# Two attention products kept in transposed order from chunk 2 on, with normalization moved to GpSimd

### What does this kernel compute?

```python
C = f_stab[:, :, None, None] * C + i_stab[:, :, None, None] * np.einsum('bhd,bhe->bhde', vt, kt)
n = f_stab[:, :, None] * n + i_stab[:, :, None] * kt
h_tilde = np.einsum('bhde,bhe->bhd', C, qt)
nq = np.einsum('bhd,bhd->bh', n, qt)[:, :, None]
denom = np.maximum(np.abs(nq), 1.0)
o = 1.0 / (1.0 + np.exp(-o_gate[:, :, t]))
y[:, :, t] = o * h_tilde / denom
...
x = y.transpose(0, 2, 1, 3).reshape(B * S, H * D)    # B=2, H=8, S=768, D=40
x = ((x @ w_a) * (x @ w_b)) @ w_out                  # 320 -> 1536 -> 320
h = x @ w_in                                         # 320 -> 2048
out = np.maximum(0.01 * h, h) @ w_out2               # 2048 -> 320
```

### What was edited?

From chunk 2 on, the weighted sums are no longer transposed by TensorE. SyncE stores `yt` to DRAM and loads it back with channels 0 to 255 as two blocks of 128 partitions and channels 256 to 319 per batch on 64 partitions (`y_ch`, in the buffer of `x0`). The norm rows are sent by DMA to one row per batch and head, VectorE inverts them there, and they go by DRAM to the same channel order, repeated for the 40 channels of a head (`r_ch`, in the buffer of `yt`). GpSimd multiplies by the gate (whose input now lies in channel order), multiplies by the inverse norm, and writes the high and low parts. The queue of SyncE does this (`turn(c - 1)`) between the loads of chunk c. Chunk 3 starts at place 33 and not 35.

```diff
--- before.py
+++ after.py
@@ -56,6 +56,12 @@
+FIRST_T = 2
+ROUND = 2 * B * L
+
+
+
+
@@ -84,7 +90,7 @@
-START = {1: 13, 2: 24, 3: 35, 4: 47, 5: 56}
+START = {1: 13, 2: 24, 3: 33, 4: 47, 5: 56}
 STEP_AT = (0, 1, 2, 3, 4, 5, 6, 8)
 GATES_PARTS_AT = (0, 2, 4)
@@ -129,6 +135,8 @@
 def build(nc, gates0_d, gates_row_d, gates_ch_d, qk_d, tok_d, o_d, w1_d, w2_d, out_d):
     a_scratch = nc.dram_tensor("a_scratch", (LATER, BH, L), F32, kind="Internal").ap()
     e_scratch = nc.dram_tensor("e_scratch", (LATER, BH, L), F32, kind="Internal").ap()
+    y_scratch = nc.dram_tensor("y_scratch", (NCH - FIRST_T, DM, B, L), F32, kind="Internal").ap()
+    r_scratch = nc.dram_tensor("r_scratch", (NCH - FIRST_T, DM, B, L), F32, kind="Internal").ap()
     ctx = ExitStack()
     with ctx:
@@ -234,6 +242,8 @@
         den = sb(att, "den", [P, H])
         den_neg = sb(att, "den_neg", [P, H])
         rden = sb(att, "rden", [P, H])
+        norm = sb(att, "norm_by_head", [P, L])
+        norm_neg = sb(att, "norm_negated", [P, L])
         att.close()
         gates0_in = sem("gates0_in")
@@ -242,6 +252,14 @@
         qk_in = [sem(f"qk_in{p}") for p in range(2)]
         qk0_in = [sem(f"qk0_in{p}") for p in range(2)]
         v_in = sem("v_in")
+        norm_in = sem("norm_in")
+        y_out_done = sem("y_out_done")
+        y_in = sem("y_in")
+        r_out = sem("r_out")
+        r_in = sem("r_in")
+        y_gated = sem("y_gated")
+        y_divided = sem("y_divided")
+        half_split = sem("half_split")
         k_in = sem("k_in")
         o_in = sem("o_in")
         m_in = sem("m_in")
@@ -439,6 +457,14 @@
             heads = slice(HU * j, HU * (j + 1))
             engine.dma_start(qk[half(b), 0, :, heads], qk_d[0, half(b), :, heads]).then_inc(qk0_in[j], 16)
+        def by_channel(buf):
+
+            return buf[:, 0:ROUND], [buf[half(b, HALF), ROUND:ROUND + L] for b in range(B)]
+
+        y_ch = x0[:].rearrange("p b d -> p (b d)")
+        r_ch = yt[:].rearrange("p b n -> p (b n)")[:, 0:B * DM]
+        o_ch = ogate[:].rearrange("p b h d -> p (b h d)")
+
         def load_v(engine, c):
             engine.dma_start(tok[:, BH * D:TOKW], tok_d[c, :, BH * D:TOKW]).then_inc(v_in, 16)
@@ -456,7 +482,7 @@
                 if p == 0:
                     sp.wait_ge(xs_ready, x0_parts(NCH))
-                    sp.wait_ge(x0_ready, 2 * NCH)
+                    sp.wait_ge(x0_ready, 2 * FIRST_T)
                 else:
                     sp.wait_ge(p2_done, TILES1 - NT1 + min((p * PAIRW - 1) // W1C + 1, NT1))
                 sp.dma_start(pair_f[p][:, 0:2 * AW].rearrange("p (k n) -> p k n", k=2)[:, :, 0:4 * P],
@@ -480,13 +506,13 @@
             def load_a(c):
                 if c >= 2:
-                    sp.wait_ge(y_ready, 2 * (c - 1))
+                    sp.wait_ge(yt_copied, 2 * (c - 1))
                 sp.dma_start(wexp[:, c % 2], a_scratch[c - 1:c].to_broadcast([P, BH, L])).then_inc(abc_in[c % 2], 16)
             def load_e(c):
-                sp.wait_ge(y_ready, 2 * c)
+                sp.wait_ge(yt_copied, 2 * c)
                 for b, rows in enumerate((HALF, D)):
                     sp.dma_start(qdec[half(b, rows)],
                                  e_scratch[c - 1:c, H * b:H * (b + 1)].to_broadcast([rows, H, L])).then_inc(eab_in, 16)
@@ -503,8 +529,44 @@
                     load_k(c)
             def load_o(c):
-                sp.wait_ge(x0_ready, 2 * c)
-                sp.dma_start(ogate[:], o_d[:, c]).then_inc(o_in, 16)
+                if c <= FIRST_T:
+                    sp.wait_ge(x0_ready, 2 * c)
+                else:
+                    sp.wait_ge(y_gated, c - FIRST_T)
+                sp.dma_start(o_ch, o_d[:, c]).then_inc(o_in, 16)
+
+            def load_by_channel(buf, src, done):
+                main, last = by_channel(buf)
+                sp.dma_start(main.rearrange("p (k n) -> p k n", k=2),
+                             src[0:2 * P].rearrange("(k p) b t -> p k (b t)", p=P)).then_inc(done, 16)
+                for b in range(B):
+                    sp.dma_start(last[b], src[2 * P:DM, b]).then_inc(done, 16)
+
+            def turn(c):
+
+                k = c - FIRST_T
+                sp.wait_ge(yt_copied, 2 * c + 2)
+                for b in range(B):
+                    for odd in range(2):
+                        row = HALF * odd + D
+                        sp.dma_start(norm[H * b + odd:H * (b + 1):2], yt[row:row + 1, b]).then_inc(norm_in, 16)
+                by_head = y_scratch[k].rearrange("(x o d) b t -> o b d x t", o=2, x=HU)
+                for b in range(B):
+                    for odd in range(2):
+                        sp.dma_start(by_head[odd, b], yt[half(odd), b].rearrange("p (x t) -> p x t",
+                                                                                 t=L)).then_inc(y_out_done, 16)
+                sp.wait_ge(y_out_done, 4 * 16 * (k + 1))
+                if k:
+                    sp.wait_ge(xs_ready, x0_parts(c))
+                load_by_channel(y_ch, y_scratch[k], y_in)
+                sp.wait_ge(den_done, 4 * B * FIRST_T + 3 * (k + 1))
+                sp.wait_ge(norm_in, 4 * 16 * (k + 1))
+                by_head = r_scratch[k].rearrange("(h d) b t -> b h d t", d=D)
+                for b in range(B):
+                    sp.dma_start(by_head[b], norm[H * b:H * (b + 1)].unsqueeze(1).to_broadcast([H, D, L])
+                                 ).then_inc(r_out, 16)
+                sp.wait_ge(r_out, 2 * 16 * (k + 1))
+                load_by_channel(r_ch, r_scratch[k], r_in)
             sp.dma_start(gates0[:], gates0_d).then_inc(gates0_in, 16)
@@ -548,10 +610,13 @@
                     sp.wait_ge(qdec_ready, c - 2)
                 load_qk(c)
                 load_e(c)
+                if c > FIRST_T:
+                    turn(c - 1)
                 load_o(c)
                 load_tok(c)
                 if c + 1 < NCH:
                     load_a(c + 1)
+            turn(NCH - 1)
             load_w2(0)
             load_ops(0)
             load_w2(1)
@@ -606,6 +671,39 @@
                                         ea_state[0:TWO, c - 1].unsqueeze(2).to_broadcast([TWO, H, DV]),
                                         ALU.mult).then_inc(sdec_ready, 1)
+            def gate_sums(c):
+                pool.wait_ge(y_in, 3 * 16 * (c - FIRST_T + 1))
+                pool.wait_ge(o_inverted, 2 * c)
+                nc.gpsimd.tensor_tensor(y_ch, y_ch, o_ch, ALU.mult).then_inc(y_gated, 1)
+
+            def x0_by_channel(c):
+                k = c - FIRST_T
+                pool.wait_ge(r_in, 3 * 16 * (k + 1))
+                pool.wait_ge(y_gated, k + 1)
+                nc.gpsimd.tensor_tensor(y_ch, y_ch, r_ch, ALU.mult).then_inc(y_divided, 1)
+                main, last = by_channel(y_ch)
+                main = main.rearrange("p (k t) -> p k t", t=CT)
+                cols = chunk_cols(c)
+                pool.wait_ge(y_divided, k + 1)
+                nc.gpsimd.tensor_scalar(xs[:, 0:2, cols], main, 1.0, 1.0, ALU.mult, ALU.mult).then_inc(xh_done, 1)
+
+                places = [(xs[half(b, HALF), 2, c * CT + b * L:c * CT + (b + 1) * L],
+                           xs[half(1 - b, HALF), 2, c * CT + b * L:c * CT + (b + 1) * L]) for b in range(B)]
+
+                pool.wait_ge(xh_done, x0_parts(c) + 1)
+                nc.gpsimd.tensor_scalar(places[0][0], last[0], 1.0, 1.0, ALU.mult, ALU.mult).then_inc(half_split, 1)
+                pool.wait_ge(half_split, 2 * k + 1)
+                nc.gpsimd.tensor_scalar(places[1][0], last[1], 1.0, 1.0, ALU.mult, ALU.mult).then_inc(xh_done, 1)
+                pool.wait_ge(xh_done, x0_parts(c) + 2)
+                nc.gpsimd.tensor_tensor(xs[:, 3:5, cols], main, xs[:, 0:2, cols].bitcast(F32),
+                                        ALU.subtract).then_inc(xs_ready, 1)
+                (high0, low0), (high1, low1) = places
+                pool.wait_ge(xs_ready, x0_parts(c) + 1)
+                nc.gpsimd.tensor_tensor(low0, last[0], high0.bitcast(F32), ALU.subtract).then_inc(half_split, 1)
+                pool.wait_ge(half_split, 2 * k + 2)
+                nc.gpsimd.tensor_tensor(low1, last[1], high1.bitcast(F32), ALU.subtract).then_inc(xs_ready, 1)
+                pool.wait_ge(xs_ready, x0_parts(c) + 2)
+
             def w1_low(j):
                 pool.wait_ge(w_high, j + 1)
                 nc.gpsimd.tensor_tensor(w1_part(j, 1, 0, W1L), w1_raw(j, W1L), w1_part(j, 0, 0, W1L).bitcast(F32),
@@ -684,12 +782,22 @@
                 w1_low(j)
             k_decayed(1)
             for c in range(2, NCH):
+                if c > FIRST_T:
+                    gate_sums(c - 1)
+
+                if c == SPANS1[-1][0]:
+                    x0_by_channel(c - 1)
                 for n in range(4):
                     mask(c, n)
                 q_decayed(c)
                 if c < NCH - 1:
                     state_decayed(c)
+                if c > FIRST_T and c != SPANS1[-1][0]:
+                    x0_by_channel(c - 1)
```

(50 more changed lines are left out.)

### What does the profiler show before the change?

The page is one execution under the profiler, slowest core; times in us unless marked ns, Lnnn a source line. Parts: engine busy times, 40 slices in busy tenths (PEclk is TensorE's granted clock), DMA queues, the critical chain, the costliest instruction groups (busy, mean ns, idle before and its releaser), DMA issues.

```text
span 426.0 us, 8342 instructions
## 1 busy us (share of the span) xinstructions
PE 420.0 (99%) x3231; PEld 386.2 (91%) x3231; DVE 224.8 (53%) x427; ACT 195.2 (46%) x408; POOL 178.8 (42%) x139
## 2 busy tenths in 40 slices
PE   8899999999999999999999999999999999999997
PEld 6799999999888788888888889999999999999997
DVE  5653757567465364223245584765455444555443
ACT  5679474543635331223233335554353444544343
POOL 1898924150601300299458787798029300000000
PEclk9999999999999999999999999999999999999999
DMA  7999237262422100500152244000050000000001
GB/s 209 387 336 377 87 77 256 72 263 72 180 82 72 32 2 3 167 13 2 34 173 77 72 146 160 2 1 2 2 160 2 2 1 2 32 32 2 2 1 63
DMA packets 14249, 38.90 MB, mean 91 GB/s; under 512 B 1770, under 2 KB 3754, under 8 KB 12930
## 3 DMA queue, kind: packets, MB, share of 16 engines
q1 hardware_dynamic: 13598, 37.21, 25.3%
q10 hardware_dynamic: 612, 1.16, 1.1%
HBM read 33.13 MB, written 2.05 MB: 83 GB/s over the span
## 4 chain that ended last, share of the span: by engine, by line
PE 96%; DMA 1%; DVE 1%; ACTq 0%; ACT 0%; issue 0%; POOL 0%; DVEq 0%; POOLq 0%
PE banks L1352 32%; PE banks L1432 20%; PE banks L1385 19%; PE banks L1412 16%; PE banks L1222 3%; PE banks L1259 2%; DMA qk_buf<-qk 1%; PE banks L1248 1%; PE banks L1268 1%; PE banks L1234 1%; PE banks L1278 1%; ACTq L440 0%; ACT y_transposed L739 0%; DVE weights L936 0%; DVE x L975 0%
## 5 line engine op out<-in xcount | busy, mean ns | idle before, releaser
L1352 PE MATMUL banks<-x_parts,w_slots 128*128 128x256 f32 (+1 forms) x768 | 142.7, 339 | 0.2
L1352 PEld LDWEIGHTS banks<-x_parts,w_slots 128*128 128x128 f32 x768 | 119.0, 189 | 16.5 <-issue 0.6
L1385 PE MATMUL banks<-x_parts,w_parts 128*128 128x256 f32 x672 | 92.4, 283 | 0.0
L1385 PEld LDWEIGHTS banks<-x_parts,w_parts 128*128 128x128 f32 x672 | 87.6, 191 | 0.5 <-ACT m_copy L833 0.2
L1432 PE MATMUL banks<-w_parts,hidden_high 128*128 128x320 f32 x348 | 78.8, 310 | 0.0
L1068 DVE TENSOR_TENSOR banks<-banks,a_copy 128x256 f32<-128x256 f32 (+1 forms) x48 | 27.0, 563 | 76.8 <-PE banks L1352 67.4
L842 ACT ACTIVATE hidden_high<-banks 128x512 fp32r<-128x512 f32 x48 | 28.7, 598 | 80.5 <-DVE banks L1132 43.2
L1412 PE MATMUL banks<-hidden_high,w_slots 128*128 128x256 f32 (+1 forms) x240 | 64.3, 342 | 0.0
L1432 PEld LDWEIGHTS banks<-w_parts,hidden_high 128*128 128x128 f32 x348 | 57.0, 189 | 0.0
L1432 PE MATMUL banks<-w_parts,hidden_low 128*128 128x320 f32 x180 | 55.6, 309 | 0.0
L812 ACT ACTIVATE hidden_high<-banks 128x256 fp32r<-128x256 f32 (+1 forms) x48 | 23.5, 490 | 68.2 <-DVE banks L1068 66.5
(11 more groups left out here) (134 smaller groups left out, 484.6 us busy)
## 6 DMA issues: line engine op xcount, KB each, us to landing
w_raw<-w SPq DMA_DIRECT2D x12, 576.0 KB, 6.5
qk_buf<-qk SPq DMA_DIRECT2D x5, 1024.0 KB, 8.7
weights<-a_scratch SPq DMA_DIRECT2D x5, 1024.0 KB, 7.0
w_raw<-w SPq DMA_DIRECT2D x8, 512.0 KB, 3.8
w_raw<-w SPq DMA_DIRECT2D x7, 320.0 KB, 4.2
tok_buf<-tok SPq DMA_DIRECT2D x5, 336.0 KB, 2.9
tok_buf<-tok SPq DMA_DIRECT2D x5, 320.0 KB, 5.1
o_gate<-og SPq DMA_DIRECT2D x5, 320.0 KB, 2.9
```

The lines of the kernel that those rows point to most:

```text
L1352: ins = nc.tensor.matmul(banks[:, bank, 0:t.size], w, xs[:, xi, t.cols], start=(n == 0), stop=(n == len(terms) - 1))
L1385: ins = nc.tensor.matmul(banks[:, bank, 0:CT], operand(pair_r[p], P, pa, a), operand(ops_r[g % 2], CT, pb, b), start=(first and k == 0), s ...
```

### How long did it take before?

| | before |
|---|---|
| time, median of 3 runs | 428.07 us (427.98 to 428.19) |
| the profiled execution | time 427.77 us, span 426.0 us |
| TensorE matmul busy | 420.0 us (99%) |
| VectorE, ScalarE, GpSimd busy | 224.8 (53%), 195.2 (46%), 178.8 us (42%) |
| longest wait of TensorE after its start | 0.7 us, once (yt copy of chunk 0) |
| granted TensorE clock | 9 in every one of the page's 40 slices |
| input matmuls of tile 23 and chunk 4's first scores | start at 105.85 and 108.82 us |
| input matmuls of tile 24 (the first that needs chunk 3's xs) | start at 110.66 us |

### What did the forecast say?

TensorE, busy 99% of the span, was taken to bound the kernel: 428.07 us less about 6 us of transposes gives 422.0, plus 1.5 us of waits gives 423.5 us, range 421.3 to 428.6.

### What happened to the run time?

Run time went up by 3.6%.

The kernel after takes 442.17 us (441.84 to 446.04, 3 runs) against 428.07 us: ratio 1.0357, 95% interval 1.0269 to 1.0444, so 14 us slower. The prediction was 423.5 us, range 421.3 to 428.6. The profiled execution after has a span of 440.1 us, that of before 426.0.

A forecast was written before the change was run, and what follows sets the result against it.

The forecast's parts named there:

- The gain: TensorE's queue: transposes of y (3.4 us) and x0 (2.7 us) in four chunks go, together about 6 us, giving 422.0.
- the length of the trip through DRAM: From the copy of yt through store, load, norm store and norm load: estimated 13 us to the last load.
- Its first steps: GpSimd's work after the last load until tile 24 may start: 2 us, by 1.26 us for a 640-wide multiply.
- The room: From chunk 3's copy at place 37 to tile 24: 5.5 tiles of 2.97 us and chunk 4's scores, about 17 us.
- The way to be slower that the prediction named: Round trips of some 20 us make chunk 3's masks and tile 24 4 to 5 us late: near 431 us; slower 0.17.
- 1.5 us of waits in all: Allowance for TensorE's waits, after its small tiles absorb about one tile of VectorE's waiting for masks.
- The wait on the masks: GpSimd's queue: chunk 3's masks behind chunk 2's gating (load about 10 us after copy, some 8 available), chunk 4's behind chunk 3's splitting.
- The earlier place of chunk 3: Chunk 3's start at place 33: its copy falls at place 37, leaving about 17 us to tile 24; no separate gain stated.
- The late part: Chunks 4 and 5: long tiles and room for the trip; no separate wait was given for them.

### Why was the prediction wrong?

**The gain was right.** The prediction put the removed transposes of four chunks at about 6 us of TensorE, 422.0 us without waits. With all transfers left out and GpSimd's work kept, the kernel takes 422.31 us, 6.1 under the kernel before on that chip.

**The step that failed is the length of the trip through DRAM: the prediction estimated 13 us to the last load, and it takes 21.9.** Chunk 3's copy of yt ends at 99.53 us and GpSimd gets the inverse norms at 121.41. Its first steps, estimated at 2 us, then take 2.3 until tile 24 may start. The room was put at about 17 us, as 5.5 tiles of 2.97 us and chunk 4's scores. That sum gives 18.2, and it counts from the place of the copy and not from its end: with all transfers left out TensorE comes to tile 24 15.7 us after the copy, and in the kernel after 17.6, with a stop of 1.8 us in it. The estimated 15 us would just have fitted; 24 don't. The wait for tile 24 is 6.6 us, and tile 24 itself then takes 6.52 us where 3.9 is usual, for it waits twice more inside (for the low parts) and runs partly at the lower clock.

The prediction gave no working for its 13 us, so which part of it was too small can't be read from it. What fills the 21.9 us, the traces show, and two things in it are large:
- The store of the inverse norms, each of 16 rows written 40 times to DRAM, lands 7.8 us after its last issue, where the store of the sums, with as many bytes and packets, takes 2.0 (8.6 against 3.7 from the first issue). With the store read from the 160 rows of yt it takes 2.05 us and the kernel 434.07 us: 8.1 of the 20 us lost between 422.3 and 442.2 belong to this one store.
- The issues. A trip has 16 DMAs on SyncE, and 13 of their issues, 0.3 to 0.9 us each, stand in the chain one after the other: 7.3 us of the 21.9. Gathering the norm rows alone, 8 KB in four DMAs, takes 2.6 us, ahead of the store of the sums.

**The main cause of the 14 us is the norm's half of the trip: the gathering of the norm rows, their store and their load.** Without it (the sums still go by DRAM) the kernel takes 423.81 us, without any trip 422.31 and with both halves 442.17: the norm's half adds 18.4 us to a trip of the sums that costs 1.5 to 2 by itself. In the chain of chunk 3 its issues and landings take 14.6 of the 21.9 us, those of the sums 5.1. The split holds in this order only: what a trip of the norms without that of the sums would cost was not measured, and a part of the 18.4 is that the two stand one behind the other. The prediction named the norm's store and load in its chain but gave them no length of their own.

**The way to be slower that the prediction named is what happened,** except for where it ends. Round trips of some 20 us were priced at 431 us, by stops of 4 to 5 us, and slower had a chance of 0.17. The traces show two stops in a row, for which the forecast had 1.5 us of waits in all. The first is 5.3 us at tile 17: tile 17 and the scores behind it take 9.36 us (81.69 to 91.05) where 4.07 is usual (2.97 for the tile, 1.1 for the scores). The second, from tile 23 to tile 25, is 9.3 us (from 112.20 to 132.19, 19.99 us, against 2.97 + 1.84 + 5.89 for the same work before, 10.70). Smaller ones between them and the lower clock make it 18.7 us. The granted clock is 0.78 of full speed from 90 to 100 us and 0.66 from 120 to 130 us, right after the stops, where it was 1.00 before: a part of the time at the lower of its two levels, 1.2 and 2.4 GHz.

**The wait on the masks was foreseen, but is not a cause by itself.** The prediction had the masks of the next chunk behind GpSimd's new work as the tight place. They are: GpSimd can gate chunk 2's sums 11.9 us after their copy (73.67 to 85.55), where 10 were estimated, and VectorE waits 6.3 us for chunk 3's masks and 11.3 for chunk 4's. But with the masks put ahead the kernel takes 443.08 us, for then the next loads of SyncE hold chunk 3: v and the gate's input stand behind the wait for chunk 2's norm store in its queue. With GpSimd's work in its place and no transfers there is no loss at all. Whether the loads ahead of the norm's half in SyncE's queue, together with the masks, would win back the first stop wasn't tried.

**The earlier place of chunk 3 was counted as room for its trip.** It gives none: with chunk 3 back at place 35 the kernel takes 442.75 us, as at place 33. Chunk 3 runs when chunk 2's trip allows, and tile 24 when chunk 3's trip does.

**The late part** was called roomy. It is, but for 1.5 us: chunk 5's xs is done so late that the second layer's first weights reach GpSimd at 203.78 us, where it was 178.12 before. GpSimd then works without a pause to past 242 us, ScalarE waits for it and VectorE for ScalarE (2.9 and 3.1 us), and TensorE stops 1.2 us at 242 us. With the faster norm store this stop is gone.

The Trainium skill ("DMA: Bandwidth & Descriptors", section "Anatomy of one DMA — SWDGE (gpsimd) path") puts the fixed cost of one DMA at about 2.0 us, most of it the receipt of the write. It says so of DMAs that GpSimd issues, and these are issued by SyncE. The stores of the sums come near it all the same: with the norm's half in the queue they landed 1.9 to 2.1 us after their last issue. With the norm's half left out, where chunk 2's store starts 2.6 us sooner, it took 3.1; why isn't shown. The norm store's 7.8 us does not fit the section's sum of a fixed part and bytes by bandwidth.

### What carries over to other kernels?

Before work moves from a busy engine to a trip through DRAM, write the trip as a chain with every issue in it (here 0.3 to 0.9 us each) and every landing (here 2 to 3 us, and 7.8 for the norm store), and compare it with the time until the first reader, on every queue that it shares. A small side result, here the norms, can cost more than the large one if it needs more steps: here it added 18.4 us to a trip that alone cost 1.5 to 2. When a stop is removed and the time stays, look for the wait that takes over: here SyncE's queue, which held the next chunk's loads behind a store's landing.

### What did the runs show of the hardware?

A store of 327,680 bytes in 640 packets of 512 B landed 7.8 us after its last issue when it read 16 rows, each 40 times (8.6 us in one case of the kernel with the masks ahead), and 2.05 to 2.07 us when it read 160 rows once, to the same place in DRAM. Counted from the first issue it was 8.6 against 3.4 us for chunk 3. For chunk 5's store packets took 54 against 26 ns, and on average 4.7 against 7.5 of the 16 DMA engines were busy. The slow one ran at a steady 43 GB/s with nearly nothing else on the queues (656 packets, 640 of them its own), so it was not contention with other loads.
